# Eight head outputs: copy out of PSUM on ScalarE and scale on GpSimd, in place of VectorE

**Profiler page.** How to read it: one execution, slowest core, us unless ns; L and a number is a source line. 1 busy time by engine, 2 the same in 40 slices (tenths; PEclk the granted TensorE clock), 3 DMA queues, 4 the chain that set the end, 5 groups by cost and what they waited for, 6 DMA issues and landing times.

```text
span 439.0 us, 8795 instructions
## 1 busy us (share of the span) xinstructions
PE 390.4 (89%) x2813; PEld 338.8 (77%) x2813; DVE 288.2 (66%) x1409; ACT 238.4 (54%) x428; POOL 232.7 (53%) x225
## 2 busy tenths in 40 slices
PE   7867579789898898897989999999999999999993
PEld 6535358578687687786779889968999999999682
DVE  4999999999999999999999966502020202122110
ACT  3535477887897888888798894123212122131220
POOL 4334599789888898899899915302011101020310
PEclk9959769998999999999898999999999999999997
DMA  5330430060150230322100107969999776777400
GB/s 121 83 70 0 129 79 2 0 178 2 27 153 2 67 112 2 110 109 77 27 2 1 28 3 261 363 245 273 399 324 340 263 267 213 261 260 262 166 24 22
DMA packets 56355, 58.46 MB, mean 133 GB/s; under 512 B 37102, under 2 KB 37102, under 8 KB 56304
## 3 DMA queue, kind: packets, MB, share of 16 engines
q1 hardware_dynamic: 52912, 52.81, 38.4%
q0 software_dynamic: 2176, 4.73, 2.9%
q10 hardware_dynamic: 1216, 0.30, 0.3%
HBM read 45.99 MB, written 13.92 MB: 136 GB/s over the span
## 4 chain that ended last, share of the span: by engine, by line
PE 38%; POOL 4%; issue 3%; DVE 2%; ACT 2%; DMA 2%; SPq 0%; POOLq 0%; DVEq 0%; ACTq 0%
PE ps_s L976 14%; PE ps_s L994 11%; PE ps_o L737 4%; PE ps_t L707 2%; PE ps_o L951 2%; POOL probs L533 2%; PE ps_o L928 2%; DMA dispatched<-x,r_slot 1%; POOL rest L528 1%; PE ps_t L904 1%; ACT pT L1083 1%; PE ps_o L916 1%; DMA scores<-dispatched 1%; ACT probs L1065 1%; POOL dispatched L542 1%
## 5 line engine op out<-in xcount | busy, mean ns | idle before, releaser
L528 POOL TENSOR_TENSOR rest<-below,scores 128x576 f32<-128x576 f32 x69 | 96.1, 1409 | 39.3 <-DVE below L1279 39.3
L737 PE MATMUL ps_o<-v_aug,pT 128*128 128x128 f32 (+2 forms) x800 | 104.0, 281 | 0.0
L737 PEld LDWEIGHTS ps_o<-v_aug,pT 128*128 128x128 f32 (+1 forms) x800 | 97.2, 187 | 1.3 <-issue 1.3
L533 POOL TENSOR_TENSOR probs<-scores,probs 128x576 f32<-128x576 f32 x66 | 93.3, 1432 | 0.6 <-ACT probs L1059 0.6
L1180 ACT ACTIVATE scores<-ps_s 128x288 f32<-128x288 f32 x64 | 26.3, 410 | 100.1 <-PE ps_s L976 99.9
L1214 DVE MAX8 cand<-scores 128x8 f32<-128x96 f32 x432 | 72.1, 240 | 2.1 <-ACT scores L1033 2.1
L707 PE MATMUL ps_t<-ident,probs 128*128 128x128 f32 x360 | 55.7, 287 | 19.4 <-ACT pT L1083 12.6
L707 PEld LDWEIGHTS ps_t<-ident,probs 128*128 128x128 f32 x360 | 40.1, 145 | 34.5 <-issue 20.2
L976 PE MATMUL ps_s<-scores 128*128 128x188 f32 (+5 forms) x448 | 64.8, 302 | 0.0
L976 PEld LDWEIGHTS ps_s<-scores 128*128 128x128 f32 x448 | 62.8, 191 | 1.0 <-issue 0.7
L597 POOL DMA_INDIRECT out_dram<-yo,numbers x15 | 13.7, 917 | 92.4 <-DVE yo L1558 74.2
(11 more groups left out here) (166 smaller groups left out, 390.2 us busy)
## 6 DMA issues: line engine op xcount, KB each, us to landing
w_sb<-in_moe_w_dram SPq DMA_DIRECT2D x9, 2048.0 KB, 11.6
scores<-in_moe_w_dram SPq DMA_DIRECT2D x7, 2048.0 KB, 14.6
dispatched<-empty SPq DMA_DIRECT2D x18, 257.0 KB, 3.7
scores<-dispatched SPq DMA_DIRECT2D x21, 192.8 KB, 3.4
out_dram<-empty SPq DMA_DIRECT2D x9, 256.0 KB, 2.6
q_nat<-in_q_dram SPq DMA_DIRECT2D x16, 128.0 KB, 2.3
v_aug<-in_v_dram SPq DMA_DIRECT2D x16, 128.0 KB, 2.4
k_nat<-in_k_dram SPq DMA_DIRECT2D x14, 128.0 KB, 2.4
```

The lines of the kernel that those rows point to most:

```text
L528: nc.gpsimd.tensor_tensor(rest[:, n % 3, :], below[:, n % 3, :], score_tile(n), ALU.mult).then_inc(rest_ready, 1)
L533: nc.gpsimd.tensor_tensor(probs[:, n % PROBS, 0:S], score_tile(n), probs[:, n % PROBS, 0:S], ALU.subtract).then_inc(masked_ready, 1)
L737: last = nc.tensor.matmul(dst, lhs, v_aug[:, g % 2, c, h, 0:width], start=(c == 0), stop=(c == TT - 1))
```

**Starting point.**

| | before |
|---|---|
| median of 3 runs (lowest to highest) | 440.61 us (440.53 to 443.17) |
| profiled execution: its time, its span | 440.81 us, 439.0 us |
| TensorE (matmul) busy | 390.4 us, 89% |
| VectorE busy | 288.2 us, 66% |
| ScalarE busy | 238.4 us, 54% |
| GpSimd busy | 232.7 us, 53% |
| mean granted TensorE clock | 0.952 |

**Computes.**

```python
scores = scale * np.matmul(q, k.transpose(0, 1, 3, 2))
kth = np.partition(scores, -top_k, axis=-1)[..., -top_k:-top_k + 1]      # top_k = 32
scores = np.where(scores >= kth, scores, -1000000000.0)
attn = np.exp(scores - np.max(scores, axis=-1, keepdims=True))
attn = attn / (np.sum(attn, axis=-1, keepdims=True) + 1e-09)
x = np.matmul(attn, v)                      # then (B*S, H*D) = (1152, 512)
logits = x @ w_gate                         # argmax picks one expert for each token
h = np.maximum(np.einsum('ecd,edf->ecf', disp, w1), 0.0)   # disp: the rows, at most 288 an expert
y = np.einsum('ecf,efd->ecd', h, w2)
out[i] = gate_w[i] * y[expert_idx[i], pos[i]]
```

**Change tried.** For the first four pairs (heads n = 0 to 7) ScalarE copies a head's 65 columns from PSUM into a new SBUF buffer `raw` (two slots). VectorE takes only the reciprocal of the row sums, from that copy. GpSimd multiplies the copy by the reciprocals into `x`, at the head of its part of group `m`. TensorE's wait before it overwrites a head's bank is now for the copy and the reciprocal in those pairs. The last four pairs are scaled by VectorE as before. The call of `add_logits` moves ahead of the reciprocal for all pairs.

```diff
--- before.py
+++ after.py
@@ -46,6 +46,7 @@
     CH = DM // P
     TURNED = {TILES * 2: 0, TILES * 3: 1, TILES * 4: 2, TILES * 5: 3, TILES * 6 - 2: 4, TILES * 6 + FULL: 5}
     VOTED = PAIRS - 2
+    SCALED = 4
     VOTE_AT = 2 * TILES - 2
     VOTES_AT = {TILES * (VOTED - 1) + 5: 0, TILES * VOTED + 5: 1}
     WIDE = D + 1 + E
@@ -121,6 +122,7 @@
         pT = sb("pT", [P, 2, TT * P])
         xT = sb("xT", [P, 2, TT * P])
         rden = sb("rden", [P, 2, TT])
+        raw = sb("raw", [P, 2, TT, D + 1])
         x = sb("x", [P, TT, B * PITCH])
         ident = sb("ident", [P, P])
         tri = sb("tri", [P, P], BF16)
@@ -250,6 +252,7 @@
         pv_done = sem("pv_done")
         norm = sem("norm")
         x_ready = sem("x_ready")
+        raw_kept = sem("raw_kept")
         xr_in_psum = sem("xr_in_psum")
         xr_copied = sem("xr_copied")
         logits_done = sem("logits_done")
@@ -325,6 +328,12 @@
         def heads_of(t):
             return [0] if t < FULL else [0, 1] if t == FULL else [1]
+
+        def head_of_x(n):
+
+            g, h = divmod(n, 2)
+            col = (g // PAIRS_PER_B) * PITCH + (g % PAIRS_PER_B) * 2 * D + h * D
+            return x[:, :, col:col + D]
         def values_of(i):
@@ -561,8 +570,20 @@
                 nc.gpsimd.tensor_tensor(picked8[:, tiles, :], here[:, tiles, :], next8[:, g % 2, tiles, :],
                                         ALU.mult).then_inc(picked_ready, 1)
+            def scale_head(n):
+
+                pool.wait_ge(raw_kept, n + 1)
+                pool.wait_ge(norm, n + 1)
+                nc.gpsimd.tensor_tensor(head_of_x(n), raw[:, n % 2, :, 0:D],
+                                        rden[:, n % 2, :].unsqueeze(2).to_broadcast([P, TT, D]),
+                                        ALU.mult).then_inc(x_ready, 1)
+
             masked = 0
             for m in range(GROUPS):
+                if m >= 8 and m % 3 == 2 and m // 3 - 2 < SCALED:
+                    scale_head(2 * (m // 3 - 2))
+                if m >= 9 and m % 3 == 0 and m // 3 - 3 < SCALED:
+                    scale_head(2 * (m // 3 - 3) + 1)
                 if m > 0 and ends_check(m - 1):
                     pick(check_of(3 * m - 3))
                 if m < GROUPS - 1:
@@ -707,6 +728,14 @@
                     last = nc.tensor.transpose(ps_t[:, c * P:(c + 1) * P], src[:, c * P:(c + 1) * P], ident[:, :])
                 last.then_inc(pT_in_psum, 1)
+            def heads_free(n):
+
+                if n <= 2 * SCALED:
+                    pe.wait_ge(raw_kept, n)
+                    pe.wait_ge(norm, n)
+                else:
+                    pe.wait_ge(x_ready, n)
+
             def weighted_values(n):
                 g, t = divmod(n, TILES)
                 pe.wait_ge(pT_copied, n + 1)
@@ -719,9 +748,9 @@
                     if g >= VOTED:
                         pe.wait_ge(votes_placed, 2 * (g - VOTED + 1))
                     if g > 0:
-                        pe.wait_ge(x_ready, 2 * g - 1)
+                        heads_free(2 * g - 1)
                 if t == FULL and g > 0:
-                    pe.wait_ge(x_ready, 2 * g)
+                    heads_free(2 * g)
                 src = pT[:, n % 2, :]
                 for h in heads_of(t):
                     for c in range(TT):
@@ -1082,6 +1111,14 @@
                     act.wait_ge(pv_done, n - 1)
                 nc.scalar.activation(pT[:, n % 2, :], ps_t[:, 0:TT * P], ACT.Copy).then_inc(pT_copied, 1)
+            def keep_head(n):
+
+                g, h = divmod(n, 2)
+                act.wait_ge(pv_done, TILES * g + (FULL + 1 if h == 0 else TILES))
+                if n > 1:
+                    act.wait_ge(x_ready, n - 1)
+                nc.scalar.activation(raw[:, h], o_slots[h][:, :, 0:D + 1], ACT.Copy).then_inc(raw_kept, 1)
+
             def copy_xT(n):
                 act.wait_ge(xr_in_psum, n + 1)
                 if n >= 2:
@@ -1144,6 +1181,9 @@
                     copy_xT(turned)
                 if 0 <= p - 3 < ALL:
                     copy_pT(p - 3)
+                    g, t = divmod(p - 5, TILES)
+                    if 0 <= g < SCALED and t in (FULL, TILES - 1):
+                        keep_head(2 * g + t // (TILES - 1))
                 if s == ALL + CHOSEN - 1:
                     router_exponentials(0)
             router_exponentials(1)
@@ -1343,24 +1383,27 @@
                 dve.wait_ge(pv_done, TILES * g + (FULL + 1 if h == 0 else TILES))
                 n = 2 * g + h
-                if n > 0:
-                    dve.wait_ge(x_ready, n)
-                nc.vector.reciprocal(rden[:, h, :], o_slots[h][:, :, D]).then_inc(norm, 1)
-                dve.wait_ge(norm, n + 1)
+                if n > 1:
+                    dve.wait_ge(x_ready, n - 1)
+                if n < 2 * SCALED:
+                    dve.wait_ge(raw_kept, n + 1)
                 if h == 0 and 2 <= g < 2 + CH:
                     add_logits(g - 2)
+                nc.vector.reciprocal(rden[:, h, :], raw[:, h, :, D] if n < 2 * SCALED else o_slots[h][:, :, D]).then_inc(norm, 1)
+                dve.wait_ge(norm, n + 1)
                 if g >= VOTED:
                     nc.vector.tensor_tensor(voted[:, n - 2 * VOTED], o_slots[h][:, :, D + 1:WIDE],
                                             rden[:, h, :].unsqueeze(2).to_broadcast([P, TT, E]),
                                             ALU.mult).then_inc(voted_ready, 1)
-                if n < 2 * PAIRS - 1:
+                if 2 * SCALED <= n < 2 * PAIRS - 1:
                     scale_head(n)
             def scale_head(n):
-                g, h = divmod(n, 2)
-                col = (g // PAIRS_PER_B) * PITCH + (g % PAIRS_PER_B) * 2 * D + h * D
-                nc.vector.tensor_tensor(x[:, :, col:col + D], o_slots[h][:, :, 0:D],
+                h = n % 2
+                if n == 2 * SCALED:
+                    dve.wait_ge(x_ready, n)
+                nc.vector.tensor_tensor(head_of_x(n), o_slots[h][:, :, 0:D],
                                         rden[:, h, :].unsqueeze(2).to_broadcast([P, TT, D]),
                                         ALU.mult).then_inc(x_ready, 1)
```

**After the run.** Change in run time: -0.94%.

| | before | after |
|---|---|---|
| median of 8 runs each (lowest to highest) | 441.56 us (440.53 to 443.17) | 437.19 us (436.23 to 440.03) |
| profiled execution: its time, its span | 440.81 us, 439.0 us | 436.23 us, 434.5 us |
| VectorE busy | 288.2 us | 284.7 us |
| ScalarE busy | 238.4 us | 240.5 us |
| GpSimd busy | 232.7 us | 238.0 us |

The ratio, after over before, is 0.9906, 95% interval 0.988 to 0.9932. By it the change gives 4.1 us (3.0 to 5.3) against the median of before. The predicted time was 437.7 us, its range 435.9 to 441.2 us.

A forecast was written before the change was run, and what follows sets the result against it. VectorE was taken to set the pace from about 88 to 190 us; 3.3 us gained there less 0.4 us lost to GpSimd's tightness gave 2.9 us and 437.7 us, range 435.9 to 441.2 us.

The forecast's parts named there:

- VectorE's term: First eight heads: eight scalings of 0.49 us leave VectorE's stream, each worth 0.41 us, a gain of 3.3 us.
- ScalarE's copies: Eight added copies of 325 columns, about 0.45 us each, 3.6 us in all, held by ScalarE's idle time without stalling VectorE.
- GpSimd's term: Eight added multiplications of 320 columns, 0.86 us each, 6.9 us in all; about 0.4 us of the gain lost.
- The warning about GpSimd: In the eight heads' stretch GpSimd becomes nearly as tight as VectorE, 10.2 of 11.5 us used; some gain may be lost.
- The way to the other side: GpSimd multiplications well over 1 us or late ScalarE copies: VectorE waits 0.8 us in each of eight groups; near 443.5 us.

**Why the prediction was right, and where it was off.**

**The main cause.** VectorE sets the pace where the first eight heads are scaled (19.7 to 19.9 of every 20 us busy, before and after), and the change takes 0.4 us out of its stream for each of the eight heads, 3.2 us in all by the two profiles: between the same two of its instructions around these heads, its stream took 109.9 us before and 106.8 us after. With the scaling put back on VectorE and all else of the change kept, the stream took 109.9 us again, and of the gain of 4.1 us on the kernel before 1.5 us were left (0.4 to 2.6; the times are 437.2 and 440.3 us). With only four of the eight heads moved the stream was 1.6 us shorter than before, in four steps of 0.4 us.

**VectorE's term, predicted 8 x 0.41 = 3.3 us: right.** The price was not the 0.49 us that a scaling takes but the 0.41 us between its start and the start of the next instruction, for the two overlap a little. It measured 0.40 us a head at the head compared, and 3.2 us in all.

**ScalarE's copies, predicted 0.45 us each and hidden: right, but by less than was thought.** They took 0.44 us, and VectorE never waited for one. The prediction put each copy 4 to 5 us ahead of the reciprocal that reads it. That held for head 0 of each pair (4.6 to 6.5 us); for head 1 it was 2.9, 1.9, 1.5 and 1.1 us, and the last copy ended 0.7 us before it was read.

**GpSimd's term: mis-sized, twice.** A multiplication was estimated at 0.86 us, from operations of 576 and 72 columns, and took 0.72 us: 5.8 us for eight, not 6.9. The idle time of the stretch was put at 11.5 us, a share of what the window of 80 to 210 us shows, but between 85 and 192 us it was 12.4 + 3.0 = 15.4 us. The prediction therefore had GpSimd nearly full (10.2 of 11.5 us) and took off 0.4 us for it, a size for which it gave no working. The way of counting was sound: the scalings and VectorE's own gain were to use up 5.8 + 3.2 = 9.0 us, and the idle time fell by 8.7 us, from 15.4 to 6.7. With the scaling put back beside the copies and GpSimd's work, VectorE's stream took what it took before, so none of the gain was lost.

**The near hit in time is partly luck.** A gain of 2.9 us was forecast and 4.1 us (3.0 to 5.3) measured. The forecast of 437.7 us started from 440.61 us, the median of three runs; the median of eight runs of the same kernel is 441.56 us, so a gain that was put too low met a start that was too low.

**The warning about GpSimd was sound, by another measure.** Adding up idle time does not give the room. With each multiplication on GpSimd done twice, 5.8 us more against 6.7 us of idle time, VectorE's stream grew by 1.5 us; with each done three times it grew by 9.7 us and the kernel was 4.1 us slower than before. What counts, once in each pair of heads, is the 0.5 us between the end of GpSimd's `picked`, a small product behind the second scaling, and VectorE's reading of it, with the 0.4 to 0.5 us that GpSimd idles between the two scalings. Past that VectorE waits (0.2 to 0.4 us in each pair with two multiplications, 1.9 to 2.0 with three).

**The way to the other side (443.5 us) did not come.** It needed multiplications well over 1 us or late copies; neither occurred. It also had VectorE wait 0.8 us in each of eight groups. Three multiplications in a row, 2.2 us on GpSimd for a head, made it wait once in each pair, in four groups, and 1.9 to 2.0 us there.

**The edit is not free of side work, but that work gives nothing measurable.** With no head moved and only the call of the logits' sum and the waits changed, the kernel took 442.07 us, ratio 0.9986 (0.9955 to 1.0017).

**What stays open.** The change measured 4.1 us (3.0 to 5.3), and the mechanism shown accounts for 3.2. The same surplus stands in other kernels. With the scaling put back VectorE's stream was as long as before, within 0.3 us throughout, and the kernel still gained 1.5 us (0.4 to 2.6); with four heads moved it gained 3.3 us (2.1 to 4.5), and the stream accounts for 1.6. With no head moved at all it was 0.6 us (-0.8 to 2.0), which neither shows nor excludes it. So it is shown that VectorE's stream falls by 0.4 us for each head moved, but not that the whole time falls in that proportion. One reason why the profiles do not show the surplus is known: the profiled execution of the kernel before took 440.81 us, 0.8 to 2.0 us less than its medians (441.56, 442.11 and 442.79 us). Late transfers of the check flags, for which VectorE waited 0.2 to 1.8 us or not at all, would make such spreads; that the kernel before waits for them more often on average was not shown. Between the spans of the profiled pair, 0.5 us is a shorter wait for such a transfer and 1.1 us a shorter run of the experts, with no cause shown for the latter.

**What to carry to other kernels.**

Price what leaves a saturated engine by the distance between the starts of its instructions, and check that what replaces it is ready when it is read. Room on the receiving engine is not the sum of its idle time: look, in each repeat of the loop, at how long before its use the last product behind the new work is ready, and add only the idle time that lies between the new work and that product. Look at the smallest margin and not at the first: here the copies' lead over their reader fell from 6.5 to 1.1 us. And an operand moved from PSUM to SBUF is not the same operand: when VectorE had both inputs in SBUF while GpSimd multiplied, the same scaling took three times as long.

**What the runs showed of the hardware.**

VectorE's multiplication of 320 columns took 0.49 us with one input in PSUM, and 1.34 to 1.46 us with both inputs in SBUF while GpSimd was in a multiplication of two SBUF tensors; it ended 0.35 to 0.36 us after GpSimd's did, each of eight times, and GpSimd's next one took 1.66 to 1.69 in place of 1.41 us. An elementwise operation of 40 columns took 0.20 us with both inputs in SBUF and GpSimd idle, and 0.20 us with one input in PSUM. GpSimd's own multiplication of 320 columns by a broadcast of 5 took 0.72 us, against 1.41 us for 576 columns of two full tensors. The small transfer of the check flags (128 values), which VectorE reads about 2 us after it is sent, landed 1.9 to 2.0 us after its issue in 72 of 96 cases (twelve in each of eight traces) and 2.1 to 3.7 us after it in the other 24; VectorE waited 0.2 to 1.8 us for 19 of these.
